# The second feed-forward's first product in quads: three in the plain way, thirteen by Strassen's seven products

**Profiler page.** How to read it: one execution, slowest core, us unless ns; L and a number is a source line. 1 busy time by engine, 2 the same in 40 slices (tenths; PEclk the granted TensorE clock), 3 DMA queues, 4 the chain that set the end, 5 groups by cost and what they waited for, 6 DMA issues and landing times.

```text
span 779.8 us, 11316 instructions
## 1 busy us (share of the span) xinstructions
PE 768.6 (99%) x4018; PEld 666.2 (85%) x4018; DVE 501.3 (64%) x778; ACT 491.1 (63%) x940; POOL 286.7 (37%) x315
## 2 busy tenths in 40 slices
PE   7999999999999999999999999999999999999998
PEld 7899999999989888888888888888888888888886
DVE  5898898898887999999887979965111111121111
ACT  5788888888998888887666767775222222222222
POOL 3346556555575532222212222237322212222221
PEclk9999999999999999999999999999999999999999
DMA  7487586676341631000000021143000100010001
GB/s 179 96 194 167 136 198 153 145 175 143 94 116 32 193 98 55 1 1 1 1 1 0 28 82 54 34 130 108 1 1 0 55 1 0 1 55 0 1 1 54
DMA packets 66503, 54.27 MB, mean 70 GB/s; under 512 B 30704, under 2 KB 54800, under 8 KB 66448
## 3 DMA queue, kind: packets, MB, share of 16 engines
q1 hardware_dynamic: 66304, 53.52, 26.6%
q10 hardware_dynamic: 144, 0.03, 0.0%
HBM read 29.40 MB, written 3.19 MB: 42 GB/s over the span
## 4 chain that ended last, share of the span: by engine, by line
PE 91%; DVE 3%; ACT 3%; DMA 1%; issue 1%; POOL 1%; SPq 0%; ACTq 0%; POOLq 0%; DVEq 0%
PE y_ps L1273 33%; PE h_ps L1252 32%; PE s_ps L1170 7%; PE pt_ps L1181 7%; PE pv_ps L1204 7%; PE pr_ps L1132 1%; PE pr_ps L1102 1%; ACT pt_hi L656 1%; PE pr_ps L1101 1%; DVE pt_lo L950 1%; PE pr_ps L1122 1%; ACT probs L649 1%; DMA w_raw<-in_moe_w_out_dram 1%; DMA raw_qk<-in_k_dram 0%; DVE nmax L937 0%
## 5 line engine op out<-in xcount | busy, mean ns | idle before, releaser
L597 POOL TENSOR_TENSOR g_lo<-f_t,g_hi 128x512 fp32r<-128x512 f32 x96 | 125.0, 1303 | 366.8 <-ACT g_hi L734 366.8
L1065 DVE TENSOR_TENSOR f_t<-h_ps,f_a 128x512 f32<-128x512 f32 x48 | 33.2, 691 | 203.4 <-ACT f_a L826 203.4
L1252 PE MATMUL h_ps<-x_lo,w_hi 128*128 128x512 f32 x384 | 149.4, 389 | 0.0
L1252 PE MATMUL h_ps<-x_hi,w_lo 128*128 128x512 f32 x384 | 149.4, 389 | 0.0
L1252 PE MATMUL h_ps<-x_hi,w_hi 128*128 128x512 f32 x384 | 149.4, 389 | 0.0
L734 ACT ACTIVATE g_hi<-f_t 128x512 fp32r<-128x512 f32 x96 | 60.8, 633 | 137.5 <-PE y_ps L1273 120.5
L950 DVE TENSOR_TENSOR pt_lo<-pt_ps,pt_hi 128x384 fp32r<-128x384 f32 x192 | 97.9, 551 | 23.1 <-ACT pt_hi L656 21.7
L656 ACT ACTIVATE pt_hi<-pt_ps 128x384 fp32r<-128x384 f32 x192 | 83.6, 488 | 24.8 <-PE pt_ps L1181 24.5
L937 DVE TENSOR_REDUCE nmax<-s_ps 128x1 f32<-128x768 f32 x96 | 90.5, 943 | 1.9 <-PE s_ps L1170 1.7
L649 ACT ACTIVATE probs<-s_ps,nmax 128x768 f32<-128x768 f32 x96 | 86.9, 905 | 3.5 <-DVE nmax L937 3.5
L1252 PEld LDWEIGHTS h_ps<-x_lo,w_hi 128*128 128x128 f32 x384 | 72.1, 188 | 15.1
(11 more groups left out here) (146 smaller groups left out, 1478.0 us busy)
## 6 DMA issues: line engine op xcount, KB each, us to landing
w_raw<-in_moe_w_in_dram SPq DMA_DIRECT2D x32, 256.0 KB, 3.0
w_raw<-in_moe_w_out_dram SPq DMA_DIRECT2D x32, 256.0 KB, 3.5
ka<-qk_b SPq DMA_DIRECT2D x31, 192.0 KB, 3.7
raw_qk<-in_q_dram SPq DMA_DIRECT2D x16, 192.0 KB, 4.1
raw_qk<-in_k_dram SPq DMA_DIRECT2D x16, 192.0 KB, 4.9
qa<-qk_lo SPq DMA_DIRECT2D x16, 192.0 KB, 3.9
qk_b<-qk_lo SPq DMA_DIRECT2D x16, 192.0 KB, 4.0
raw_v<-in_v_dram SPq DMA_DIRECT2D x16, 192.0 KB, 2.7
```

The source lines that it names most:

```text
L597: pool.tensor_tensor(g_lo[n % 2][:, :], f_t[n % 2][:, :], g_hi[n % 2][:, :].bitcast(F32), ALU.subtract).then_inc(g_lo_done, 1)
L1065: dve.tensor_tensor(f_t[n % 2][:, :], h_ps[n % 4][:, :], f_a[n % 2][:, :], ALU.subtract).then_inc(g_done, 1)
L1252: last = pe.matmul(h_ps[n % 4][:, :], w[f][:, ws], x[:, cols], start=(kt == 0 and i == 0), stop=(kt == KT - 1 and i == 2))
```

**Old kernel.**

| what | before |
| --- | --- |
| median time | 781.56 us (3 runs, 781.46 to 781.70) |
| span of the profiled execution | 779.8 us |
| PE busy | 768.6 us, 99% |
| DVE busy | 501.3 us, 64% |
| ACT busy | 491.1 us, 63% |
| POOL busy | 286.7 us, 37% |
| chain that ended last, PE's share | 91% (y_ps L1273 33%, h_ps L1252 32%) |
| h_ps L1252 matmuls, both feed-forwards | 3 x 384, 512 columns, 389 ns each as recorded |
| g_lo L597 on POOL, 128x512 | 1303 ns each |
| g_hi L734 on ACT, 128x512 | 633 ns each |
| f_a L826 on ACT (Tanh), 128x512 | 599 ns each |
| f_t L1065 on DVE (h minus tanh), 128x512 | 691 ns each |
| x_lo L986 on DVE, 128x512 from PSUM | 685 ns each |
| w_hi L698 on ACT, 128x1024 | 1046 ns each |

**Computes.**

```python
S, D = 768, 64            # batch 2, heads 8: 1536 tokens of 512
x = attention(q, k, v, centroids)                 # (1536, 512)

def _moe_ref(x, w_in, w_out, a, b):               # first feed-forward, 512 -> 2048 -> 512
    h = x @ w_in
    P = a[0] + a[1] * h + a[2] * h*h + a[3] * h*h*h
    Q = 1.0 + np.abs(b[0]) * np.abs(h) + np.abs(b[1]) * h*h
    return (P / (Q + 1e-06)) @ w_out

def _moe2_ref(x, w_in, w_out):                    # second feed-forward, 512 -> 2048 -> 512
    h = x @ w_in
    g = h - np.tanh(h)
    return g @ w_out
```

**Patch.** The first feed-forward keeps its 48 tiles. The second is cut into 16 steps: two stages of 768 tokens, eight quads each. A quad is the two hidden tiles q and q+8, taken together with all 768 tokens of the stage and the whole model dimension. Its first product is a 2x2 block product (tokens in two halves of 384, model dimension in two halves of 256, features in two tiles of 128).

Steps 0 to 2 compute the four blocks plainly, 12 matmuls of 384 columns each, 48 in all. Steps 3 to 15 compute them by Strassen's method in Winograd's form: seven products of 6 matmuls each, 42 in all, on four sums of weight blocks (made anew by VectorE for every step, from weights loaded in every stage) and four sums of token blocks (made by VectorE once per stage, 12 operations of 768 columns with their splitting, the first of them behind the last activation of the first layer). Two PSUM banks serve the seven products; ScalarE copies and VectorE adds between them. The second product has as many matmuls as before, 36 of 512 columns in a step. GpSimd splits the activation in pieces of 768 columns. Weights pass through three buffers (w_in) and two (w_out).

```diff
+    QUADS = NF // 2
+    STEPS = 2 * QUADS
+    KQ = 2 * P
+    BLOCK_A = 2 * HALF
+    WQ_BUFS, WO_BUFS = 3, 2
+    PLAIN = 3
...
+        SUMS_AT, S_HI_AT = {}, {}
+        BORDER_SUMS, BORDER_S_HI = ((0, 1, 2), (3,)), (0,)
+        STEP_SUMS_AT = {0: ((0, 4), (0, 5), (0, 6), (0, 7)), 1: ((0, 8), (0, 9), (0, 10), (0, 11)), 2: ((1, 0), (1, 1)),
+                        3: ((1, 2), (1, 3), (1, 4)), 4: ((1, 5), (1, 6), (1, 7)), 5: ((1, 8), (1, 9)),
+                        6: ((1, 10), (1, 11))}
...
@@ scalar
+            for e in range(STEPS):
...
+                g2_high(e, 1)
...
+                elif later:
+                    copy_p5(e + 1)
+                    copy_p1(e + 1)
+                if e + 2 < STEPS:
+                    wq_high(e + 2)
+                if later:
+                    if not plain:
+                        copy_u2(e + 1)
+                    tanh2(e + 1, 0)
+                    if plain:
+                        copy_block(e + 1, 1)
+                    wo_high(e + 1)
+                    g2_high(e + 1, 0)
+                for stage_s, k in STEP_S_HI_AT.get(e, ()):
+                    sums_high(stage_s, k)
+                if later and not plain:
+                    copy_c21(e + 1)
...
@@ vector
+            def weight_sums(e):
+                raw = wq_raw[e % WQ_BUFS]
+                b12, b22, b11, b21, t1, t2_, t3, t4 = [raw[:, k * KQ:(k + 1) * KQ] for k in range(8)]
...
+                link(dve.tensor_tensor(t1, b12, b11, ALU.subtract))
+                link(dve.tensor_tensor(t2_, b22, t1, ALU.subtract))
+                dve.tensor_tensor(t3, b22, b12, ALU.subtract).then_inc(wq_sums, 1)
+                dve.tensor_tensor(t4, b21, t2_, ALU.subtract).then_inc(wq_sums, 1)
...
+            def add_c12(e):
+                dve.wait_ge(prod_done, made(e, P3))
+                dve.wait_ge(copy_done, copied(e, COPY_U2))
+                dve.tensor_tensor(h2[0][:, 0:HALF], Z_BANK[:, 0:HALF], u2_sb[:, :], ALU.add).then_inc(add_done, 1)
...
+            for e in range(STEPS):
...
+                for stage_s, i in STEP_SUMS_AT.get(e, ()):
+                    token_sums(stage_s, i)
+                if e + 2 < STEPS:
+                    wq_low(e + 2)
+                if plain:
+                    take_block(e + 1, 0)
+                elif later:
+                    add_c12(e + 1)
+                    add_c22(e + 1)
+                if e + 3 < STEPS:
+                    weight_sums(e + 3)
+                if later:
+                    g2_of(e + 1, 0)
+                    if plain:
+                        take_block(e + 1, 1)
+                    else:
+                        add_c11(e + 1)
+                    wo_low(e + 1)
...
+                if later:
+                    g2_of(e + 1, 1)
...
@@ tensor
+            def product(e, which, bank, start, weight, x_of):
+                b = e % WQ_BUFS
+                for j in range(2):
+                    hi = wq_hi[b][:, (weight - 1) * KQ + j * P:(weight - 1) * KQ + (j + 1) * P]
+                    lo = wq_lo[b][:, weight * KQ + j * P:weight * KQ + (j + 1) * P]
+                    for i, (w, part) in enumerate(((hi, 0), (lo, 0), (hi, 1))):
+                        last = pe.matmul(bank[:, 0:HALF], w, x_of(part, j), start=(start and j == 0 and i == 0),
+                                         stop=(j == 1 and i == 2), skip_group_check=True)
+                last.then_inc(prod_done, 1)
...
-            for n in range(1, N2):
-                if n + AHEAD < N2:
-                    hidden(n + AHEAD)
-                output(n)
+            output(0, (0, 1, 3, 2)).then_inc(y_done, 1)
+            for n in range(1, N1 - AHEAD):
+                hidden(n + AHEAD)
+                whole_output(n)
+            c12(0)
+            whole_output(N1 - 3)
+            c22(0)
+            output(N1 - 2, (0, 1))
+            c11(0)
+            output(N1 - 2, (2, 3)).then_inc(y_done, 1)
+            c21(0)
+            whole_output(N1 - 1)
+            for e in range(STEPS):
+                later, plain = e + 1 < STEPS, e + 1 < PLAIN
+                if plain:
+                    c12(e + 1)
+                elif later:
+                    p5(e + 1)
+                    p1(e + 1)
+                output2(e, 0, (0, 1))
+                if plain:
+                    c22(e + 1)
+                elif later:
+                    p3(e + 1)
+                    p6(e + 1)
+                output2(e, 0, (2, 3))
+                if plain:
+                    c11(e + 1)
+                elif later:
+                    p7(e + 1)
+                output2(e, 0, (4, 5))
+                if plain:
+                    c21(e + 1)
+                elif later:
+                    p2(e + 1)
+                output2(e, 1, (0, 1))
+                if later and not plain:
+                    p4(e + 1)
+                output2(e, 1, (2, 3))
+                output2(e, 1, (4, 5))
```

More of the change, by code:

```diff
@@ new lines, in clustered_attention_then_two_ffns @@
+        s_hi, s_raw, s_lo = [None, None], [None, None], [None, None]
+        with ExitStack() as first_use:
+            out_sb = sb(first_use, "out_sb", [P, T, DM])
+        s_hi[0] = sb(ctx, "s_hi0", [P, 4, BLOCK_A], F32R)
+        s_raw[0], s_lo[0] = landed("s0", [P, 4, BLOCK_A])
+        tok_sum = [sb(ctx, f"tok_sum{i}", [P, BLOCK_A]) for i in range(2)]
+        p1_sb = sb(ctx, "p1_sb", [P, HALF])
+        sb(ctx, "pad_p1", [P, 128])
+        s_hi[1] = sb(ctx, "s_hi1", [P, 4, BLOCK_A], F32R)
@@ new lines, in clustered_attention_then_two_ffns @@
+        s_raw[1], s_lo[1] = landed("s1", [P, 4, BLOCK_A])
+        wo_hi, wo_raw, wo_lo = [], [], []
+        for i in range(WO_BUFS):
+            raw, lo = landed(f"wo{i}", [P, 2 * DM])
+            wo_raw.append(raw)
+            wo_lo.append(lo)
+            wo_hi.append(sb(ctx, f"wo{i}_hi", [P, 2 * DM], F32R))
+        wq_hi, wq_raw, wq_lo = [], [], []
+        for i in range(WQ_BUFS):
+            raw, lo = landed(f"wq{i}", [P, 8 * KQ])
+            wq_raw.append(raw)
+            wq_lo.append(lo)
+            wq_hi.append(sb(ctx, f"wq{i}_hi", [P, 7 * KQ], F32R))
@@ L339, in wait_weights, with counted @@
                 engine.wait_ge(w_lo_dve, DVE_CHUNKS.index(c) + 1)
-        EVICT_AT = {NF * j + NF + 2: j for j in range(1, 2 * NB - 1)}
+        EVICT_AT = {NF * j + NF + 2: j for j in range(1, NB - 1)}
         FIRST_EVICT = NF + 2
+        C12, C22, C11, C21 = range(1, 5)
+        P5, P1, P3, P6, P7, P2, P4 = range(1, 8)
+        Z_BANK, Y_BANK = h_ps[0], h_ps[1]
+        OUT_BANK = [h_ps[2], h_ps[3]] + y_ps
+        def counted(e, plain, each):
+            return plain * min(e, PLAIN) + each * max(e - PLAIN, 0)
@@ new lines, in made, with finished, copied, added @@
+        def made(e, product):
+            return counted(e, 4, 7) + product
+        def finished(e):
+            return made(e, C21 if e < PLAIN else P4)
+        COPY_C12, COPY_C11 = range(1, 3)
+        COPY_P5, COPY_P1, COPY_U2, COPY_C21 = range(1, 5)
+        TAKE_C22, TAKE_C21 = range(1, 3)
+        ADD_C12, ADD_C22, ADD_C11 = range(1, 4)
+        def copied(e, copy):
+            return counted(e, 2, 4) + copy
+        def added(e, add):
+            return counted(e, 2, 3) + add
+        def wait_z_bank(engine, e):
+            if e < PLAIN:
+                engine.wait_ge(copy_done, copied(e, COPY_C11))
+            else:
+                engine.wait_ge(add_done, added(e, ADD_C11))
@@ L837, in _ @@
+            copy_x(LAST_PAIR, 0)
+            for n in range(3, N1):
+                tile1(n)
                 if n == 3:
@@ L840, in _ @@
                     round_weights(c)
-            g_high(N2 - 1)
-            copy_out(NB - 1)
+                if n in S_HI_AT:
+                    sums_high(0, S_HI_AT[n])
+                if n in WQ_HI_AT:
+                    wq_high(WQ_HI_AT[n])
+                if n in WO_HI_AT:
+                    wo_high(WO_HI_AT[n])
+            copy_block(0, 0)
+            g_high(N1 - 1)
+            tanh2(0, 0)
+            copy_block(0, 1)
+            for k in BORDER_S_HI:
+                sums_high(0, k)
+            g2_high(0, 0)
+            wq_high(1)
+            tanh2(0, 1)
+            x2_high(NB - 1)
+            for e in range(STEPS):
+                stage, q = divmod(e, QUADS)
+                ends, later, plain = q == QUADS - 1, e + 1 < STEPS, e + 1 < PLAIN
+                g2_high(e, 1)
+                if stage > 0 and q == 0:
+                    copy_out(stage - 1, 4)
+                if plain:
+                    copy_block(e + 1, 0)
+                elif later:
[15 more added lines that the diff above has]
+                    copy_c21(e + 1)
+                if ends:
+                    copy_out(stage, 0)
+                if later:
+                    tanh2(e + 1, 1)
+                if ends:
+                    copy_out(stage, 2)
+            copy_out(1, 4)
         @block.vector
@@ new lines, in _ @@
+            for n in range(3, N1):
```

(68 more changed lines are left out.)

390 lines of the change are left out of this document (282 added, 108 removed).

**Forecast.** TensorE was taken to bound both feed-forwards. Removing 130.0 us of matmuls and adding 120.1 gave minus 10 us, with 1 us allowed for small waits; the forecast was 772.3 us, range 770.0 to 776.5.

**After the run.** The edit saved 0.59% of the run time.

| | before | changed |
| --- | --- | --- |
| median time | 781.63 us (4 runs) | 777.14 us (776.31, 776.37, 777.91, 778.25) |
| ratio | | 0.9941, 95% interval 0.9927 to 0.9955 |
| span of the profiled execution | 779.8 us | 774.3 us |
| start of the last matmul | 776.19 us | 770.63 us |

The kernel is 4.5 us faster, about half of the 9.3 us forecast, and the time lies outside the range. Two lines of the page of the changed kernel: the engines' busy time, and GpSimd's splits, now 768 columns wide.

A forecast was written before the change was run, and what follows sets the result against it.

The forecast's parts named there:

- What bounds the kernel: Both feed-forwards: TensorE is busy throughout, so a matmul taken away comes off the end if other engines keep up.
- The loads: A Strassen step of 15.4 us: VectorE 8 us, about 11 with token sums and adds; ScalarE about 9, GpSimd 4.
- The arithmetic of the first product: Second feed-forward: 576 matmuls of 512 columns go, 130.0 us; 690 of 384 come, 120.1 us; minus 10 us.
- The price of a 384-column matmul: First product of the second feed-forward: 0.174 us per matmul, taken from attention's range of 0.174 to 0.18.
- the three attention rows: Profile rows of attention's 384-column matmuls, each with its own weight load, cited for starts 0.18 us apart.
- 1 us of waits: Allowance of 1 us for small waits, added to TensorE's sum.
- The second product stays the same: Second feed-forward: the second product's matmul time was put at no change.
- The first sums should hide: At the border, TensorE runs some microseconds behind VectorE, so the first sums should cost no time.
- its case on the slow side: VectorE at 2.77 us per 1024 columns beside GpSimd: steps of 21 and 16 us, about 28 us added; slower 0.04.

**Why the prediction was half right.**

**What bounds the kernel: right.** The forecast said that TensorE bounds the second feed-forward and that matmuls taken away there come off the end. From 560 to 740 us TensorE is never idle in the changed kernel either. The loads were foreseen too: a Strassen step of 15.6 us keeps VectorE busy for 9.1, ScalarE for 8.2 and GpSimd for 4.4 us, where the forecast had 8 to 11, 9 and 4.

**The arithmetic of the first product: right.** 576 matmuls of 512 columns at 0.2267 us go (130.6 us) and 690 of 384 columns at 0.1743 us come (120.3 us): minus 10.3 us, where the forecast had minus 10. With every quad plain the kernel took 787.4 us; with thirteen by Strassen and the stop below removed, 774.25. That is 13.2 us for 78 matmuls less. The price of a 384-column matmul, 0.174 us, was chosen at the lower end: the three attention rows that the forecast shows start 0.18 us apart, and with 0.18 its sum would have been minus 5.8 instead of minus 10. The choice was right by measurement (0.1743), though those rows do not show it. Its own terms, minus 10 and 1 us of waits, make about 772.6 and not the 772.3 that the forecast states.

**"The second product stays the same": the main term that failed.** The forecast put the 576 matmuls of the second product at no change. They are as many, but they start 0.2309 us apart instead of 0.2267, 2.4 us in all. Runs of 384-column and of 512-column matmuls now alternate, and after a turn the pace needs six to nine matmuls to settle. In the kernel before, with nothing changed but 384 instead of 512 columns in the first product, the 512-column matmuls of the second slowed to 0.2298 us; with heavy extra work on VectorE and ScalarE and no other size they stayed at 0.2267 us. With all of VectorE's sums left out they were still slow (0.2302). The forecast never asked what neighbours of another size do to a matmul. What in TensorE has to settle stays open.

**"The first sums should hide", with 1 us for small waits: failed.** TensorE stopped once, for 2.0 us, in the second of the plain steps, before the last of its four blocks. VectorE reached the copy that frees the block's bank late, behind four token operations and a split of weights, and one of the four took 2.48 us beside GpSimd instead of 0.96. The forecast had named this collision, as a rate for whole steps in its case on the slow side, but gave it little weight. It is a wait of 1.5 us on one operation with a bank behind it, and no step was bound by it. With the copy moved ahead of three of the operations, and of the split, the stop was gone, and the last matmul started 2.1 us earlier, counted from a matmul at 500 us that both kernels share.

**The clock: not in the forecast.** 6 of 15 executions had a mean granted clock of 0.998; in two series they form a group 1.7 and 1.9 us above the others. The one of them that was traced shows about ten matmuls at 1.2 instead of 2.4 GHz, from 1.3 us after that stop on, 1.6 us in excess. The four runs at first split two and two, so the median carries 0.8 us of it. The kernel without the stop did not show it in eight executions, nor did the one with every quad plain in six, and both have no stop there. That the stop brings the lower clock on is likely by this count, but no run shows why it does so in some executions and not in others. On one chip the kernel without the stop is 3.2 us faster than the changed one by the medians.

**The sum.** Minus 10.3, plus 2.4 (second product), plus 2.1 (the stop, and a slow first matmul behind it), gives minus 5.8. The traces agree: from a matmul at 500 us that both share to the last one it is 270.10 us instead of 275.85, 5.75 less. Ahead of it the changed kernel's trace is 0.2 us longer, which is within what executions of one kernel differ by; the median adds 0.8 for the clock; and the time outside the profiled span is 2.1 us instead of 1.8, for a reason that was not looked for. Together this is the measured minus 4.5.

So the main cause of the outcome is that Strassen and the new tiling take 10.3 us of matmul time from a TensorE that is always busy, and that 2.4 us of it are given back to the alternation of sizes, 2.1 us to one stop, and 0.8 us of the median to the clock behind it. The forecast had 1 us for small waits and nothing for the other two.

**What to carry to other kernels.**

Cost a matmul in the company that it will have: where runs of 384 and 512 columns alternated, a pair of turns cost 0.067 us in runs of 12 and 0.033 us with a 512-column run of 6 between. Fewer and longer runs did not help here: 3 pairs in a step lost as much as 5. With only two banks for the products, look for the one VectorE operation behind which the bank's copy stands, and put the copy first; sums without a deadline can stand behind it. Here a stop of TensorE of 2.0 us cost nearly twice its length (3.7 us) in the execution where the clock fell behind it, so a short stop in the middle of dense matmuls is worth removing for more than its own time.

**What the runs showed of the hardware that was not expected.**

- Turns between 384 and 512 columns: 0.026 us over six matmuls to 384, 0.041 us over nine to 512; settled paces 0.1733 and 0.2267 us. Both paces are 13.3 ns above the columns at 2.4 GHz (160.0 and 213.3 ns). Behind an unsettled run of 6 matmuls of 512 columns the turn to 384 costs only 0.004 us. The Trainium skill, page "TensorE: Matmul & The Clock Gate", section "Back-to-back issue gap", gives the columns at 2.4 GHz plus about 2.5 ns for an isolated matmul, which makes 215.8 ns for 512 columns, an estimate by that page. For a stream of pairs of weight load and matmul it gives about 131 ns. The traces agree with neither: they show 226.7 ns with a fresh weight load for every matmul, and the measurement decides.
- Which part of TensorE's path needs to settle is open. A first product and a second product of one size (the kernel before, 0.2267 us in both) alternate in the same way without any loss.
- Behind a stop of 2.0 us the clock fell for 3 us in the one such execution that was traced, beginning 1.3 us after TensorE had resumed, and did not fall in seven other traces; behind stops of 4.7, 6.3 and 6.4 us, one trace each, it was at half from the first matmul on.
- Outside the matmuls struck by a stop or the clock, TensorE's way through the second feed-forward repeats to 0.02 us: seven traces of the changed kernel took 270.10 to 270.12 us from a shared matmul at 500 us to the last one, on three chips.
